# SyncE's register reads ahead of its waits, and an earlier turn of a block's hidden values, in an attention and expert kernel

## The edit

On SyncE, `tile` reads the address of the tile's result and both bounds of the following loop before it waits for the result; `single` reads the start of the next block and the address of its own result before its first wait. On TensorE, the second half of a block's first layer is cut after 4 of its 12 products instead of after 6; the order of the products is unchanged.

```diff
-                def load_block(i):
-                    r = sp.value_load(starts[0:1, bass.ds(i, 1)], min_val=0, max_val=ROWS - P)
-                    sp.dma_start(rows_1[:], rows_dram[bass.ds(r, P), :].rearrange("(b p) d -> p b d", p=P)
+                def start_of(i):
+                    return sp.value_load(starts[0:1, bass.ds(i, 1)], min_val=0, max_val=ROWS - P)
+
+                def load_block(start):
+                    sp.dma_start(rows_1[:], rows_dram[bass.ds(start, P), :].rearrange("(b p) d -> p b d", p=P)
                                  ).then_inc(b_rows_in, 16)
...
+                    r = sp.value_load(y_first[0:1, bass.ds(e, 1)], min_val=0, max_val=YROWS - TOK2)
+                    lo, hi = first_of(sp, e), end_of(sp, e)
                     sp.wait_ge(r_ready, e + 1)
                     sp.nop(nofuse=True)
-                    r = sp.value_load(y_first[0:1, bass.ds(e, 1)], min_val=0, max_val=YROWS - TOK2)
                     sp.dma_start(y_dram[bass.ds(r, TOK2), :].rearrange("(b p) d -> p b d", p=P),
                                  x2[:, :, 0:DM]).then_inc(y_out, 16)
+                    return lo, hi
 
                 def single(i):
+                    start, r = start_of(i + 1), sp.value_load(y_starts[0:1, bass.ds(i, 1)], min_val=0,
+                                                              max_val=YROWS - TOK2)
                     sp.wait_ge(b_turned_x, i + 1)
                     sp.nop(nofuse=True)
                     sp.wait_ge(b_meta_used, i + 1)
                     sp.nop(nofuse=True)
-                    load_block(i + 1)
+                    load_block(start)
                     sp.wait_ge(b_r_ready, i + 1)
                     sp.nop(nofuse=True)
-                    r = sp.value_load(y_starts[0:1, bass.ds(i, 1)], min_val=0, max_val=YROWS - TOK2)
...
                 def expert(e, later, ks):
-                    tile(e, later, ks)
-                    with sp.Fori(first_of(sp, e), end_of(sp, e)) as i:
+                    lo, hi = tile(e, later, ks)
+                    with sp.Fori(lo, hi) as i:
                         single(i)
...
-                def block_first(par, half, ks):
+                def block_first(par, half, steps):
...
-                    for k in ks:
-                        done = three(h_bank[half][:], [
-                            (xb_hi[:, k, :], xb_lo[:, k, :], w[0][:, cs, k * P:(k + 1) * P],
-                             w[1][:, cs, k * P:(k + 1) * P])], k == 0, k == KD - 1)
+                    for m in steps:
+                        k = m // 3
+                        x = (xb_hi, xb_hi, xb_lo)[m % 3]
+                        done = pe.matmul(h_bank[half][:], x[:, k, :], w[(0, 1, 0)[m % 3]][:, cs, k * P:(k + 1) * P],
+                                         start=m == 0, stop=m == 3 * KD - 1)
...
                 def single(e, par, i, later):
                     pe.wait_ge(b_xl_ready, i + 1)
-                    block_first(par, 0, range(KD)).then_inc(b_h_ready, 1)
-                    block_first(par, 1, range(KD // 2))
+                    block_first(par, 0, range(3 * KD)).then_inc(b_h_ready, 1)
+                    block_first(par, 1, range(4))
                     if later:
                         pe.wait_ge(xl2_ready, e + 2)
                     turn_hidden(i, 0)
-                    block_first(par, 1, range(KD // 2, KD)).then_inc(b_h_ready, 1)
+                    block_first(par, 1, range(4, 3 * KD)).then_inc(b_h_ready, 1)
```

More of the change, by code:

```diff
@@ L482, in _ @@
                 sp.wait_ge(table_ready, 1)
-                load_block(0)
+                load_block(start_of(0))
                 with sp.Fori(0, E // 2 - 1) as pr:
```

## The program it belongs to

```python
top2 = np.argpartition(-noisy_logits, 2, axis=1)[:, :2]
...
for e in range(E):                                # 8 experts
    for k in range(2):
        mask = top2[:, k] == e
        ...
        h = np.maximum(x[mask] @ w1[e], 0.0)      # 512 -> 1024
        out[mask] += top2_w[mask, k, None] * (h @ w2[e])   # 1024 -> 512
```

## Where the time went without the edit

| what | value |
|---|---|
| median of 3 timed runs | 1136.41 us (1131.09 to 1137.75) |
| profiled execution, its time | 1132.12 us |
| profiled execution, its span | 1130.3 us |
| TensorE (PE) busy | 1050.8 us, 93% |
| VectorE (DVE) busy | 660.3 us, 58% |
| ScalarE (ACT) busy | 480.8 us, 43% |
| granted TensorE clock, mean | 0.975 |
| PE in the chain that ended last | 78% |
| SyncE's queue (SPq) in that chain | 3% |

### Profiler output for the unedited kernel

One profiled execution on the slowest core, in us unless ns is written; L12 is line 12 of the kernel. 1 busy time (PEld: TensorE's weight loads), 2 busy tenths in 40 slices (PEclk: granted clock), 3 DMA queues, 4 the chain that ended last, 5 costly groups with the idle time before them and its releaser, 6 DMA issues.

```text
span 1130.3 us, 18418 instructions
## 1 busy us (share of the span) xinstructions
PE 1050.8 (93%) x5845; PEld 920.9 (81%) x5846; DVE 660.3 (58%) x1967; ACT 480.8 (43%) x988; POOL 127.0 (11%) x130
## 2 busy tenths in 40 slices
PE   5699799999999999999992999999999999999996
PEld 4588689888889888988971979897978878888794
DVE  6777666867766676664655545463544535436322
ACT  6766465555556455444441323242323323224211
POOL 0000000110020020020022121112121121111211
PEclk9799899999999999999995999999999999999999
DMA  6479943343342242132353424352532434423312
GB/s 185 138 224 345 347 145 101 99 134 91 104 140 85 84 148 79 65 113 75 113 164 135 154 81 145 98 178 74 167 110 76 156 105 145 143 82 128 107 46 93
DMA packets 80147, 146.96 MB, mean 130 GB/s; under 512 B 12749, under 2 KB 13389, under 8 KB 80081
## 3 DMA queue, kind: packets, MB, share of 16 engines
q1 hardware_dynamic: 70640, 125.91, 35.0%
q0 software_dynamic: 9440, 20.22, 5.1%
HBM read 109.31 MB, written 47.57 MB: 139 GB/s over the span
## 4 chain that ended last, share of the span: by engine, by line
PE 78%; DVE 5%; issue 4%; DMA 4%; ACT 4%; SPq 3%; POOL 1%; DVEq 1%; ACTq 0%; POOLq 0%
PE bank L1209 22%; PE bank L1211 22%; PE bank L1210 22%; PE bank L1190 3%; DMA rows<-rows_scratch 2%; PE bank L1177 2%; PE bank L1235 1%; PE bank L1156 1%; PE bank L1321 1%; PE bank L1157 1%; ACT x_sc L583 1%; DMA stage_a<-in_w_second 1%; PE bank L1328 1%; DVE x_sc L788 1%; SPq L364 1%
## 5 line engine op out<-in xcount | busy, mean ns | idle before, releaser
L1209 PE MATMUL bank<-w_hi,g_hi 128*128 128x512 f32 x312 | 127.4, 408 | 1.1 <-DVE g_lo L1109 0.2
L1211 PE MATMUL bank<-w_hi,g_lo 128*128 128x512 f32 x312 | 122.5, 393 | 0.0
L1210 PE MATMUL bank<-w_lo,g_hi 128*128 128x512 f32 x312 | 122.2, 392 | 0.0
L643 ACT ACTIVATE relu<-bank 128x384 f32<-128x384 f32 x96 | 47.1, 491 | 163.1 <-PE bank L1211 155.7
L739 ACT ACTIVATE g_hi<-bank 128x384 fp32r<-128x384 f32 x64 | 31.5, 492 | 159.2 <-PE bank L1211 159.2
L843 DVE SCALAR_TENSOR_TENSOR relu<-relu,sb_scale 128x384 f32<-128x384 f32 x96 | 59.2, 617 | 68.4 <-ACT relu L643 67.4
L506 POOL DMA_INDIRECT rows_scratch<-x,slot x36 | 38.8, 1077 | 528.7 <-DVE x L924 519.6
L1076 DVE SCALAR_TENSOR_TENSOR g_lo<-bank,g_hi 128x384 fp32r<-128x384 f32 x64 | 35.5, 555 | 82.6 <-ACT g_hi L739 77.1
L583 ACT ACTIVATE x_sc<-x_sc,least 128x256 f32<-128x256 f32 (+1 forms) x144 | 69.8, 487 | 16.6 <-DVE least L788 16.2
L837 DVE TENSOR_TENSOR w_now_lo<-stage_a,w_now_hi 128x1024 fp32r<-128x1024 f32 x48 | 58.7, 1223 | 28.3 <-ACT w_now_hi L637 22.7
L788 DVE CUSTOM_DVE_ANT_0 x_sc<-bank,nbias 128x256 f32<-128x256 f32 (+1 forms) x144 | 52.9, 404 | 32.6 <-PE bank L1157 24.1
(11 more groups left out here) (202 smaller groups left out, 2817.3 us busy)
## 6 DMA issues: line engine op xcount, KB each, us to landing
stage_a<-in_w_first SPq DMA_DIRECT2D x92, 256.0 KB
stage_a<-in_w_second SPq DMA_DIRECT2D x92, 256.0 KB
qk_raw<-in_qk SPq DMA_DIRECT2D x144, 128.0 KB, 2.7
y_scratch<-x SPq DMA_DIRECT2D x21, 768.0 KB, 8.7
stage_b<-in_w_first SPq DMA_DIRECT2D x28, 256.0 KB
stage_b<-in_w_second SPq DMA_DIRECT2D x28, 256.0 KB
rows_scratch<-x SPq DMA_DIRECT2D x24, 258.0 KB, 8.1
rows<-rows_scratch SPq DMA_DIRECT2D x8, 774.0 KB, 5.9
```

The costliest lines, as they stand in the source:

```text
L643: act.activation(relu[:, (t * C1 + c) % GR, :], h_bank[c % 2][:, 0:TOK1], ACT.Relu).then_inc(relu_ready, 1)
L1209: pe.matmul(psum, lh, rh, start=(first and n == 0), stop=False)
L1210: pe.matmul(psum, lh, rl, start=False, stop=False)
L1211: done = pe.matmul(psum, ll, rh, start=False, stop=(last and n == len(pairs) - 1))
```

## Timing with the edit

Change in run time: -0.61%.

| | before | after |
|---|---|---|
| median, us | 1136.28 (14 runs) | 1128.55 (14 runs, 1124.91 to 1133.87) |
| ratio of the times, 95% interval | | 0.9939 (0.9924 to 0.9954) |
| profiled execution, span, us | 1130.3 | 1126.8 |
| PE busy, us | 1050.8 | 1051.8 |
| granted TensorE clock, mean | 0.975 | 0.971 |

The ratio says 0.61% faster, 6.9 us. The lines of the matmuls in blocks are now L1362 (first layer) and L1214 to L1216 (second layer), the turn of the hidden values is L1370, that of the rows L1333.

What follows compares the result with a forecast made beforehand. TensorE was taken to set the pace, one 128x512 product every 0.23 us. Savings of 4.5 us (rows wait) and 2.5 us (turn), 7 us of 1136.4, gave 1129.5 us, range 1125 to 1135.

Steps and rivals of the forecast that it cites:

- SyncE's reads: Wait for the next block's rows load, 5.3 us over 8 waits: nearly all should go, counted as 4.5 us.
- the earlier turn: Transposes at the fifth product close the hole before the second layer: net 0.15 us in 17 blocks, 2.5 us.
- the two holes: TensorE's waits in single blocks: for the next block's rows (5.3 us, 8 waits), and before the second layer (17 blocks).
- forecast 1.2 us: Net earlier departure of the rows load on SyncE, more than TensorE's average wait of 0.66 us for it.
- a hole of 0.25 us in every block: Engine time lost before the first second-layer product, whose weight load comes 0.54 us after the one before; 17 blocks.
- 0.1 us for relu: Relu ends at 977.46, transposes move to about 977.56: only 0.1 us to spare, so they may wait 0.1 us.
- The way to the other side: Transposes wait for relu, say 0.3 us more per block, and the added read eats most of SyncE's lead: 1139 us.
- The added read: SyncE's read of y_starts ahead of the rows load, counted at about 0.7 us.

## Afterwards

### Why the prediction was right

The forecast was 1129.5 us, from 7 us saved: 4.5 us from SyncE's reads and 2.5 us from the earlier turn. Measured were 1128.55 us and a ratio of 0.9939, 6.9 us saved. The direction and the two holes that close were right. Both terms were off inside, and that their sum came out so near is in part luck: in the profiled blocks the reads gave 3.0 us, the turn 2.9 us and both together 5.7 us.

**Main cause.** The change fills two kinds of short holes in TensorE's sequence of products in the experts' 17 single blocks. Eight of these blocks come right behind an expert's tile, nine behind another block. The holes are the wait for the rows of the next block (in the eight) and the wait in front of the second layer (in the nine). With TensorE's turn alone the kernel took 0.9979 of the time before (interval 0.9957 to 1.0), with SyncE's reads alone 0.9956 (0.9934 to 0.9978). In the profiles the 17 blocks together took 222.7 us before, 219.8 us with the turn alone, 219.7 us with the reads alone and 217.0 us with both.

**The reads: the load leaves 1.5 us earlier (forecast 1.2 us).** From the tile's result to SyncE's load of the next block's rows it was 5.29 us before and 3.81 us after. TensorE's wait for that load fell from 5.3 us in 8 waits to 0.7 us in one. So the hole closed as forecast. But the forecast of 4.5 us took nearly all of the removed wait as saved. With the reads alone the eight blocks behind a tile saved only 3.0 us. More would have been there: with only a tile's reads moved, and the same lead for the load in most blocks, they saved 7.1 us, which is also more than the 5.3 us that the list of waits shows for the late rows. The rest came back as a new wait about 1.3 us further on. TensorE's signal (the semaphore increment that tells ScalarE that the second half of the hidden values is transposed) came up to 1.1 us late: in one block of the kernel after, the four transposes started at 979.97 us, ScalarE at 981.71 us; in a block behind a block that distance is 0.63 us. In the kernel before the signal was late too, mostly by 0.2 to 0.6 us and once by 1.1 us, but TensorE was then waiting for the rows anyway, which hid it. In five blocks of the kernel after it cost 3.9 us.

**What makes the signal late** is shown in part. ScalarE waits there for nothing but this signal, and the trace has the increment itself late, by the same time. With one or two of the tile's three output scatters left out it was never late in the one profile of each. With two thirds of the tile's store to scratch left out it was late in two of eight blocks. So the evidence points to the traffic of the tile's result, with the scatter in it, which is still under way about 6 us behind that result. It is no proof: the kernel with only a tile's reads moved has all of that traffic, and its profile has no late signal either. The delay is not of a fixed length. Over all profiles the late starts of ScalarE in the five middle blocks behind a tile (those between 700 and 1000 us) fall into three narrow groups, 7.83 to 7.89, 8.54 to 8.74 and 9.26 to 9.43 us after the block's start. With the second transposes 0.45 us earlier, and all else as in the full change, ScalarE was due at 7.85 us and started at 7.86 to 7.89 us, which is the first of these groups. With VectorE's low part earlier as well it was due at 7.46 us, and was held until the same time, 7.83 to 7.89 us, in three of the five in one kernel and in all five in another. What lets go at these times no run here shows.

My theory that the completions of the rows load hold the signal fell: with the load sent later by one more register read, four signals were late all the same. On completions the Trainium skill, page "DMA: Bandwidth & Descriptors", section "Why a DMA increments its semaphore by 16 and not by 1", says that each of up to 16 engines of a transfer writes its own increment when its data has landed; the trace agrees, with 16 updates for a rows load of the kernel before, spread over 0.33 us in one block (9.68 to 10.01 us after its start). Whether it is such writes, of the scatters, that TensorE's own increment queues behind, no run here shows. A rival that was not tested is the recording itself: in the five middle blocks of the kernel after, the trace has only 5 to 13 of the 48 landings of the three scatters, and with one scatter it has 16 of 16. So records are lost in the stretch in which the signals are late, though also in the kernel with only a tile's reads moved, in which none was.

Moving only a tile's reads ahead, and not a block's, was better than moving all of them: 1126.26 against 1128.30 us, 2.1 us in the means of ten runs each (95% interval 0.5 to 3.6), and 101.6 us against 105.7 us for the eight blocks in their profiles. Why it makes the late signals fewer stays open, since the load left at the same time in both.

**The turn: 0.36 us in nine blocks, not 0.15 us in seventeen.** The forecast took a hole of 0.25 us in every block and charged 0.1 us for relu, which ends just before the earlier transposes. In the nine blocks that follow another block the length fell from 12.67 to 12.31 us. The hole was larger, with the slower restart of the product behind it: 0.51 us from the last product of the first layer to the first of the second, and 0.30 us to the next, where 0.23 us is usual, so about 0.36 us in all. And relu cost nothing, since only the weight load of the transposes waited for it (0.21 us) and the transposes themselves started on time. In the eight blocks behind a tile the turn won nothing; the forecast had read its hole in one of these. There VectorE makes the low part of the turned values only at 5.37 us after the block's start, before and after, because it is still at the index steps and the memset. With the low part put ahead of that memset it started at 4.90 us, and the kernel with a tile's reads and the turn went from 0.9922 to 0.9880 of the time before, 4.0 us in the means (95% interval 1.2 to 6.8). Nine times 0.36 is 3.2 us, seventeen times 0.15 is 2.5 us: two wrong factors, a product that is nearly right by luck.

**The way to the other side**, that the earlier transposes wait for relu by more than the hole and that the added read eats the lead, did not happen. The added read is real, and with 0.84 to 0.89 us behind a tile dearer than the 0.7 us counted, but the lead was still 1.5 us.

**What was left to win.** With only a tile's reads ahead, both turns two products earlier and VectorE's low part first, the kernel took 1120.39 us against 1135.75 us, ratio 0.9865 (0.9839 to 0.9891): about 15 us instead of 7. All 17 blocks then run at 12.3 to 12.45 us, which the 48 products at 0.227 us (10.9 us) and the 12 transposes, with their restarts, nearly fill.

### What to carry to other kernels

When a wait is removed, look at what else was late behind it: a wait of 0.4 to 1.0 us per block hid a signal that came 0.2 to 1.1 us too late, and about half of the gain of the earlier load went there (3.9 of 7.1 us). A loop whose first pass runs beside other work (here the store, scatter and index chain of a tile) is to be counted apart from its later passes; the same edit was worth 0.36 us in one kind and nothing in the other. Where a consumer needs a value soon, make it two products earlier if its producer allows: the earlier turn did not stop the signal from being held, but with 0.45 us of slack, which cost nothing, delays of up to 0.4 us whose cause was never found were absorbed.

### What was not expected of the hardware

- TensorE's signal for a finished group of transposes, 0.29 us after the start of the last transpose in nearly all cases, took 0.66 to 1.40 us in six of the eight blocks behind a tile of the kernel after (0.53 to 1.38 us in seven of eight before), always at the same place beside the scatter and store of a tile's result, while the products behind it started every 0.23 us without a gap.
- TensorE's late signals arrive at certain times and not after a fixed delay: in 14 profiles ScalarE's late starts in the five middle blocks behind a tile lie at 7.83 to 7.89, 8.54 to 8.74 or 9.26 to 9.43 us after the block's start, 37 of them, whether the signal was due at 7.46, 7.9 or 8.3 us.
- A register read on SyncE is not of one price: right behind the issue of the tile's store the first read took 0.27 or 0.28 us in all eight blocks of the kernel after and the second 0.84 to 0.89 us (in the kernel before 0.27 or 0.28 us, and 0.60 to 0.88 us).
- The weight load of a transpose can wait 0.2 us for its operand without the transpose starting late.
